# Loading the second tile's rows before the third chunk of weights, rounding the second chunk earlier, and starting the second softmax one step sooner

## The chip, the cores and the metric

The kernel runs on one core of a Trainium2 chip. The metric is the time of one execution in microseconds (us) on the device. Engines are named as the profile does or by their full names: PE (TensorE, matrix products), DVE (VectorE), ACT (ScalarE), POOL (GpSimd), and SP (SyncE), which here only issues DMAs. Each engine works through its own list of instructions in order; an instruction that waits for a semaphore holds up everything behind it in its list.

## The reference

Three stages on 8192 tokens of width 192:

```python
def _attn_ref(x, weight_gen):            # x (2, 4096, 192), weight_gen (2, 4096, 8, 7)
    w = softmax(weight_gen, axis=-1)     # over 7 taps, per token and head
    x_pad = np.concatenate([zeros((B, 6, D)), x], axis=1)
    # out[s] = sum over k of w[s, head, k] * x_pad[s + k], per head of 24 channels
    ...
def _moe_ref(x, w_in, w_out):            # w_in (192, 2048), w_out (2048, 192)
    h = x @ w_in
    g = np.where(h > 0, h, np.exp(np.minimum(h, 0)) - 1)
    return g @ w_out
def _moe2_ref(x, w_in, w_out):           # the same shapes
    h = x @ w_in
    return (h * np.clip(h + 3, 0, 6) / 6) @ w_out
```

The output is `_moe2_ref(_moe_ref(_attn_ref(...)))`. All values are float32.

## The kernel before

**Tiles, phases, steps.** The tokens are worked in 16 tiles of 512 (4 rows for each of 128 partitions; a row is 192 values). Each tile passes through two phases, one for each pair of weight matrices. A phase has 16 steps, one for each 128 columns of the hidden width 2048. Step f makes h for its 128 hidden columns (`first_lower`, `first_upper`, lines L413 and L433), turns it into g, and four steps later (`LAG = 4`) multiplies g with w_out into the sums in `acc` (`tail_lower`, `tail_upper`, `main_lower`, `main_upper`, L446 to L475). h, pre, g_full, g_hi and g_lo each have four buffers (`RING = 4`), so the h of step f needs the g_full of step f - 4 to be done.

**Two numbers for one.** To keep accuracy every operand of TensorE is split into a rounded part (_hi) and a remainder (_lo). ScalarE rounds (`cut_weight`, `round_g`, `round_x`, `round_y`), and GpSimd subtracts to get the remainder (`cut_weight` L1259, `cut_g` L1265). One step in the first layer is: TensorE h; ScalarE negates and clips it (L728, only in the first 11 steps of the kernel; later VectorE clamps it, L1039); ScalarE exp (L716 or L719); VectorE g_full (`make_g`, L1048); ScalarE g_hi (L735); GpSimd g_lo (L1265); TensorE's second product, which needs g_hi and g_lo.

**Weights.** The weights are loaded once, in 8 chunks of 4 steps (chunks 0 to 3 for the first layer), through two staging slots. A chunk consists of four DMAs' worth of data: stage_in (256 KB), stage_tail (two of 64 KB and one of 128 KB) and stage_out (384 KB). It is rounded in four pieces; piece n belongs to chunk n // 4, and n % 4 says which: 0 in_hi/in_lo, 1 in_tail, 2 out_hi/out_lo, 3 out_tail. Pieces 0 to 7 (chunks 0 and 1) are rounded before the first step. For the others the table `cut_step` names the step, counted from the first phase, at which ScalarE rounds the piece and GpSimd makes its remainder. `load_chunk(c)` waits until GpSimd is through with the chunk that had the slot before (`stage_lo` at least 4(c - 1)).

**Convolution and softmax.** VectorE makes softmax and convolution of the tiles ahead between its other work: 20 numbered operations per tile (`convolve`, counted by the semaphore `att`). 0 and 1 subtract the maximum; then ScalarE does exp (`soften`); 2 to 5 normalize; 6 to 19 are the tap products (L995) and sums (L978, L985), the last two writing conv and conv_tail. For tile 0 GpSimd does three of the taps. For tile 1 the operands lie in PSUM: ScalarE copies the softmax weights there (`move_soft`, L768), and VectorE's operation 6 waits for this copy and for x. This happens during the first phase; the table `ops_at` says which operations stand behind which step. TensorE transposes the convolved tile at steps 10 to 12 (`x_ready_to_turn` waits for all 20 operations), and ScalarE and VectorE split it (`round_x`, `cut_x`) for the next phase.

**What sets the order.** Everything is written out by hand: each engine's list is the order of the calls in its block, and the tables above. SyncE's list is one queue for all loads: `load_gen(0)`, x of tile 0, chunks 0 and 1, `load_gen(1)`, chunk 2, `load_x(1)`, chunk 3 and so on. `load_x(1)` waits for the first tile's tap work, since x_tile is one buffer (`tap_pool` 4, `att` 17).

Of the kernel before, what the change touches and what calls it, by code (L numbers as in the profile page):

```python
# [55 lines left out]
def build_program(nc, x, weight_gen, w_in1, w_out1, w_in2, w_out2, out):  # L56
# [13 lines left out]
    chunks = steps // chunk_steps  # L70
# [17 lines left out]
    with ExitStack() as ctx:  # L88
# [6 lines left out]
        def sem(name):  # L95
# [54 lines left out]
                     for i in range(2)]  # L150
# [79 lines left out]

        cut_step = dict(zip(range(8, 8 * chunks), (2, 3, 4, 5, 6, 7, 8, 9, 10, 11, 12, 13, 15, 16, 17, 18,
                                                   20, 21, 22, 23, 26, 27, 40, 42)))

        def cuts_at(step):
            return [n for n, at in cut_step.items() if at == step]
# [49 lines left out]
        def row_of(t):  # L287
            return (t + edge) % tiles * tile_rows
# [12 lines left out]
        def _(sp):  # L301
            def by_step(ap):
                return ap.rearrange("p (c u k) -> p c u k", u=2, k=P)

            def load_chunk(c):

                layer, n, slot = c // chunks, c % chunks, c % 2
                hid = slice(n * chunk_cols, (n + 1) * chunk_cols)
                if c >= 2:
                    sp.wait_ge(stage_lo, 4 * (c - 1))  # L310
                done = stage_loaded[slot]
                sp.dma_start(stage_in[:, slot, :], w_in[layer][0:P, hid]).then_inc(done, 16)
                tail_rows = w_in[layer][P:d_model, hid]
                for u in range(2):
                    sp.dma_start(by_step(stage_tail[0:tail, slot, :])[:, :, u, :], by_step(tail_rows)[:, :, 1 - u, :]
                                 ).then_inc(done, 16)
                sp.dma_start(stage_tail[tail:P, slot, :], tail_rows).then_inc(done, 16)
                sp.dma_start(stage_out[:, slot, :, :],
                             w_out[layer][:, n * chunk_steps:(n + 1) * chunk_steps, :]
                             ).then_inc(stage_out_loaded[slot], 16)  # L320

            def load_gen(t):
                if not (isinstance(t, int) and t == 0):
                    sp.wait_ge(att, (t - 1) * ATT_OPS + ATT_GEN)
                sp.dma_start(gen[:, :], gen_rows[:, row_of(t):row_of(t) + tile_rows, :].rearrange("p r k -> p (r k)")
                             ).then_inc(gen_loaded, 16)
# [25 lines left out]
            load_chunk(0)  # L352
            load_chunk(1)
            load_gen(1)
            load_chunk(2)
            load_x(1)
            load_chunk(3)
            load_chunk(4)
            load_gen(2)
# [340 lines left out]
        def _(act):  # L700
# [64 lines left out]
            def move_soft(t, dst):  # L765

                act.wait_ge(att, t * ATT_OPS + 6)
                nc.scalar.activation(dst, soft[:, :], ACT.Copy).then_inc(soft_moved, 1)  # L768
# [64 lines left out]

            soften(0)
            move_soft(0, soft_first)
            for n in range(4):
                cut_weight(n)
            for part in range(4):
                round_x(0, 0, 1, part)
            for n in range(4, 8):  # L840
                cut_weight(n)

            def during_first(f):
                if f == 1:
                    soften(1)
                for n in cuts_at(f):
                    cut_weight(n)
                if f == 2:
                    move_soft(1, soft_second)
                if f == 12:  # L850
                    for part in range(3):
                        round_x(1, 0, 0, part)
                if f == 13:
                    round_x(1, 0, 0, 3)
# [77 lines left out]
        def _(dve):  # L932
# [213 lines left out]

            def ops_at(f):

                return {0: (0, 1), 2: (2, 3, 4, 5), 3: (6, 7), 4: (8, 9), 5: (10,), 6: (11, 12), 7: (13,),
                        8: (14, 15), 9: (16, 17), 10: (18, 19)}.get(f, ())  # L1150

            def second_ops(f):
# [219 lines left out]
```

## Time and profile before

| | us |
|---|---|
| median of 3 runs | 1171.1 (1170.37 to 1171.53) |
| the profiled execution | 1168.65 |
| its span, first to last instruction | 1166.9 |
| TensorE busy | 1151.5 (99%) |
| VectorE busy | 898.1 (77%) |
| GpSimd busy | 781.9 (67%) |
| ScalarE busy | 765.2 (66%) |

The span leaves out what lies around the instructions, 1.75 us in this execution. An engine is busy while an instruction of it runs; register, branch, semaphore and DMA-issuing instructions do not count. TensorE's granted clock is 0.999 of full speed over the execution.

The profile has several views. The chain of waits starts at the last instruction and goes back, at each step to what released it. The windows show the busy time of each engine in a stretch. The timeline lists the instructions in order of time; a bracket behind one says how long its engine had been idle before it, and what ended this.

### The profile page before, as it was taken

To read this page: it belongs to the slowest core of one execution; us is meant where nothing else is said; L and a number is where in the kernel's file an instruction comes from. 1 tells how busy PE (TensorE), PEld (TensorE's weight loads), DVE (VectorE), ACT (ScalarE), POOL (GpSimd) and SP (SyncE) were. 2 spreads that over 40 slices of the span, in tenths; PEclk is the share of its full clock that TensorE was granted. 3 is DMA by queue.
4 is the path that set the end of the run, shared out by engine and by line. 5 is a ranking of instruction groups with operands and counts; after the bars stand their busy time and mean duration, and the time that the engine had idled before them with its cause. 6 is when DMAs were issued, how large, how long until landed. Compare 5 with 4: busy or idle time off the path is not lost.

```text
span 1166.9 us, 26783 instructions
## 1 busy us (share of the span) xinstructions
PE 1151.5 (99%) x9788; PEld 925.2 (79%) x9788; DVE 898.1 (77%) x1302; ACT 765.2 (66%) x1324; POOL 781.9 (67%) x601
## 2 busy tenths in 40 slices
PE   7999999999999999999999999999999999999998
PEld 5777778888888888878888888888888878788886
DVE  6789787888878878788787878878788787876443
ACT  5875666666667666666666666666666666666665
POOL 7897676675756757566675766757567576666654
PEclk9999999999999999999999999999999999999999
DMA  7321111020100202011020110201001011000101
GB/s 201 103 68 38 12 32 48 15 65 0 52 26 13 65 0 65 13 31 47 0 78 0 31 47 13 65 0 51 27 13 51 13 31 47 27 14 0 29 1 41
DMA packets 61313, 43.03 MB, mean 37 GB/s; under 512 B 46948, under 2 KB 55266, under 8 KB 61280
## 3 DMA queue, kind: packets, MB, share of 16 engines
q1 hardware_dynamic: 61280, 42.60, 12.9%
q8 instruction: 20, 0.33, 0.1%
q14 instruction: 13, 0.11, 0.0%
HBM read 24.89 MB, written 6.29 MB: 27 GB/s over the span
## 4 chain that ended last, share of the span: by engine, by line
PE 94%; DVE 2%; POOL 2%; DMA 1%; ACT 1%; SPq 0%; issue 0%; DVEq 0%; POOLq 0%
PE h L413 43%; PE acc L465 29%; PE acc L446 19%; DMA x_tile<-in_x 1%; PE h L433 1%; DVE g_full L1048 1%; PE acc L475 1%; POOL g_lo L1265 1%; DVE tap L995 0%; PE acc L455 0%; DVE pre L1039 0%; POOL g_full L1306 0%; DVE acc L978 0%; POOL in_lo L1259 0%; ACT g_hi L735 0%
## 5 line engine op out<-in xcount | busy, mean ns | idle before, releaser
L1265 POOL TENSOR_TENSOR g_lo<-g_full,g_hi 128x512 fp32r<-128x512 f32 x511 | 715.4, 1402 | 371.8 <-ACT g_hi L735 369.3
L735 ACT ACTIVATE g_hi<-g_full 128x512 fp32r<-128x512 f32 x512 | 322.7, 630 | 112.4 <-PE acc L475 101.9
L1039 DVE TENSOR_SCALAR pre<-h 128x512 f32<-128x512 f32 x245 | 168.9, 689 | 132.8 <-PE h L433 131.8
L719 ACT ACTIVATE pre<-pre 128x512 f32<-128x512 f32 x245 | 155.0, 633 | 164.6 <-DVE pre L1039 161.6
L1052 DVE SCALAR_TENSOR_TENSOR g_full<-pre,h 128x512 f32<-128x512 f32 x256 | 174.9, 683 | 106.0 <-ACT pre L722 105.4
L722 ACT ACTIVATE pre<-h 128x512 f32<-128x512 f32 x256 | 152.5, 596 | 104.9 <-PE h L433 102.4
L413 PE MATMUL h<-feed_hi,in_lo 64*128 64x512 f32 x512 | 200.8, 392 | 2.9 <-DVE g_full L1048 2.9
L446 PE MATMUL acc<-g_lo,out_tail 64*128 64x512 f32 x508 | 201.1, 396 | 2.3 <-POOL g_lo L1265 2.3
L433 PE MATMUL h<-feed_tail,in_tail_hi 64*128 64x512 f32 x512 | 202.5, 396 | 0.0
L433 PE MATMUL h<-feed_hi,in_lo 64*128 64x512 f32 x512 | 200.6, 392 | 0.0
L413 PE MATMUL h<-feed_hi,in_hi 64*128 64x512 f32 x512 | 200.4, 391 | 0.0
L413 PE MATMUL h<-feed_lo,in_hi 64*128 64x512 f32 x512 | 200.4, 391 | 0.0
L413 PE MATMUL h<-feed_tail,in_tail_hi 64*128 64x512 f32 x512 | 200.4, 391 | 0.0
L433 PE MATMUL h<-feed_hi,in_hi 64*128 64x512 f32 x512 | 200.4, 391 | 0.0
L433 PE MATMUL h<-feed_lo,in_hi 64*128 64x512 f32 x512 | 200.3, 391 | 0.0
L455 PE MATMUL acc<-g_hi,out_tail 64*128 64x512 f32 x508 | 198.9, 391 | 0.9 <-DVE conv_tail L985 0.9
L455 PE MATMUL acc<-g_lo,out_tail 64*128 64x512 f32 x508 | 198.9, 392 | 0.0
L475 PE MATMUL acc<-g_lo,out_hi 64*128 64x512 f32 x508 | 198.8, 391 | 0.0
L465 PE MATMUL acc<-g_lo,out_hi 64*128 64x512 f32 x508 | 198.8, 391 | 0.0
L475 PE MATMUL acc<-g_hi,out_lo 64*128 64x512 f32 x508 | 198.8, 391 | 0.0
L475 PE MATMUL acc<-g_hi,out_hi 64*128 64x512 f32 x508 | 198.8, 391 | 0.0
L465 PE MATMUL acc<-g_hi,out_hi 64*128 64x512 f32 x508 | 198.8, 391 | 0.0
(132 smaller groups left out, 3282.8 us busy)
## 6 DMA issues: line engine op xcount, KB each, us to landing
x_tile<-in_x SPq DMA_DIRECT2D x13, 960.0 KB, 4.8
result<-o_tile SPq DMA_DIRECT2D x16, 384.0 KB, 2.5
stage_out<-in_moe_w_out SPq DMA_DIRECT2D x8, 384.0 KB, 4.3
stage_in<-in_moe_w_in SPq DMA_DIRECT2D x8, 256.0 KB, 2.9
gen<-in_weight_gen SPq DMA_DIRECT2D x16, 112.0 KB, 2.5
stage_tail<-in_moe_w_in SPq DMA_DIRECT2D x16, 64.0 KB, 3.1
stage_tail<-in_moe_w_in SPq DMA_DIRECT2D x8, 128.0 KB, 4.0
x_tile<-in_x SPq DMA_DIRECT2D x2, 384.0 KB, 3.4
```

Of the source, the lines that this page charges most:

```text
L413: mm = nc.tensor.matmul(h_bank[f % RING][:, :], weight[lower, layer, w], moving[feed][lower, :], start=part == 0, stop=False)
L433: mm = nc.tensor.matmul(h_bank[f % RING][:, :], weight[upper, layer, w], moving[feed][upper, :], start=False, stop=closes)
L446: mm = nc.tensor.matmul(acc_tail[acc][:, :], out_tail[lower, layer, f, :], (g_hi, g_lo)[part][lower, f % RING, :], start=f == 0 and part = ...
L455: mm = nc.tensor.matmul(acc_tail[acc][:, :], out_tail[upper, layer, f, :], (g_hi, g_lo)[part][upper, f % RING, :], start=False, stop=f == ...
L465: mm = nc.tensor.matmul(acc_main[acc][:, :], (out_lo, out_hi, out_hi)[part][lower, layer, f, :], (g_hi, g_hi, g_lo)[part][lower, f % RING, :],
L475: mm = nc.tensor.matmul(acc_main[acc][:, :], (out_lo, out_hi, out_hi)[part][upper, layer, f, :], (g_hi, g_hi, g_lo)[part][upper, f % RING, :],
L719: nc.scalar.activation(pre[:, slot, :], pre[:, slot, :], ACT.Exp).then_inc(pre_ready, 1)
L722: nc.scalar.activation(pre[:, slot, :], h_bank[slot][:, :], ACT.Relu, bias=0.5, scale=SIXTH).then_inc(pre_ready, 1)
L735: nc.scalar.activation(g_hi[:, f % RING, :], g_full[:, f % RING, :], ACT.Copy).then_inc(hi_ready, 1)
L1039: nc.vector.tensor_scalar(pre[:, f % RING, :], h_bank[f % RING][:, :], 0.0, None, ALU.min).then_inc(min_ready, 1)
L1052: nc.vector.scalar_tensor_tensor(out=g_full[:, slot, :], in0=pre[:, slot, :], scalar=1.0, in1=h_bank[slot][:, :], op0=ALU.min, op1=ALU.mul ...
L1265: nc.gpsimd.tensor_tensor(g_lo[:, slot, :], g_full[:, slot, :], g_hi[:, slot, :].bitcast(F32), ALU.subtract).then_inc(lo_ready, 1)
```

## The change

There are four edits. `load_x(1)` moves ahead of `load_chunk(2)` in SyncE's list. ScalarE rounds pieces 4 to 7 ahead of the four parts of `round_x(0, ...)` and no longer behind them. The exp of the second tile's softmax is issued behind step 0 and no longer behind step 1, and VectorE's operations 2 and 3 behind step 1 and no longer behind step 2. And in `cut_step` pieces 18 and 19 go from steps 12 and 13 to 13 and 14, and pieces 24 to 27 from steps 20 to 23 to steps 19 to 22.

```diff
--- before.py
+++ after.py
@@ -230,8 +230,8 @@
 
 
 
-        cut_step = dict(zip(range(8, 8 * chunks), (2, 3, 4, 5, 6, 7, 8, 9, 10, 11, 12, 13, 15, 16, 17, 18,
-                                                   20, 21, 22, 23, 26, 27, 40, 42)))
+        cut_step = dict(zip(range(8, 8 * chunks), (2, 3, 4, 5, 6, 7, 8, 9, 10, 11, 13, 14, 15, 16, 17, 18,
+                                                   19, 20, 21, 22, 26, 27, 40, 42)))
 
         def cuts_at(step):
             return [n for n, at in cut_step.items() if at == step]
@@ -352,8 +352,8 @@
             load_chunk(0)
             load_chunk(1)
             load_gen(1)
+            load_x(1)
             load_chunk(2)
-            load_x(1)
             load_chunk(3)
             load_chunk(4)
             load_gen(2)
@@ -833,15 +833,13 @@
 
             soften(0)
             move_soft(0, soft_first)
-            for n in range(4):
+            for n in range(8):
                 cut_weight(n)
             for part in range(4):
                 round_x(0, 0, 1, part)
-            for n in range(4, 8):
-                cut_weight(n)
 
             def during_first(f):
-                if f == 1:
+                if f == 0:
                     soften(1)
                 for n in cuts_at(f):
                     cut_weight(n)
@@ -1146,7 +1144,7 @@
 
             def ops_at(f):
 
-                return {0: (0, 1), 2: (2, 3, 4, 5), 3: (6, 7), 4: (8, 9), 5: (10,), 6: (11, 12), 7: (13,),
+                return {0: (0, 1), 1: (2, 3), 2: (4, 5), 3: (6, 7), 4: (8, 9), 5: (10,), 6: (11, 12), 7: (13,),
                         8: (14, 15), 9: (16, 17), 10: (18, 19)}.get(f, ())
 
             def second_ops(f):
```

SyncE's list, at its fourteenth place, from before (-) to after (+):

```order
 L318 DMA stage_out<-in_moe_w_out 128x4x192
 L325 DMA gen<-in_weight_gen 128x224
+L347 DMA x_tile<-in_x 128x1920
 L312 DMA stage_in<-in_moe_w_in 128x512
 L315 DMA stage_tail<-in_moe_w_in 64x2x128 x2
 L317 DMA stage_tail<-in_moe_w_in 64x512
 L318 DMA stage_out<-in_moe_w_out 128x4x192
-L347 DMA x_tile<-in_x 128x1920
 L312 DMA stage_in<-in_moe_w_in 128x512
```

The load of x_tile passed the DMAs of chunk 2 and nothing else.

ScalarE's list from the rounding of the first chunk to the first exponentials, from before (-) to after (+); L709 is `cut_weight`, L758 `round_x`, L728 and L716 the negation and exp of h, L763 the exp of the softmax:

```order
+L709 ACTIVATE in_hi<-stage_in 128x512
+L709 ACTIVATE in_tail_hi<-stage_tail 128x512
+L709 ACTIVATE out_hi<-stage_out 128x512
+L709 ACTIVATE out_tail<-stage_out 128x4x64
 L758 ACTIVATE feed_hi<-acc 128x512
 L758 ACTIVATE feed_tail<-acc 64x2x128 x2
 L758 ACTIVATE feed_again<-feed_tail 64x512
-L709 ACTIVATE in_hi<-stage_in 128x512
-L709 ACTIVATE in_tail_hi<-stage_tail 128x512
-L709 ACTIVATE out_hi<-stage_out 128x512
-L709 ACTIVATE out_tail<-stage_out 128x4x64
```

The four roundings of chunk 1 passed the four instructions of `round_x`. The softmax's exp, further on in the list, now stands ahead of the second negation.

VectorE's list from its softmax operations 0 and 1 of tile 1 to its first tap product, before:

```order
L956 TENSOR_REDUCE soft_max<-gen 128x32
L959 TENSOR_TENSOR soft<-gen,soft_max 128x224
L1048 SCALAR_TENSOR_TENSOR g_full<-pre,h 128x512 x2
L962 TENSOR_REDUCE soft_sum<-soft 128x32
L965 TENSOR_SCALAR soft_sum<-soft_sum 128x32
L968 RECIPROCAL soft_rec<-soft_sum 128x32
L971 TENSOR_TENSOR soft<-soft,soft_rec 128x224
L1048 SCALAR_TENSOR_TENSOR g_full<-pre,h 128x512
L995 TENSOR_TENSOR acc<-x_tile,acc 128x768
```

and after (two lines fewer stand above these in the file):

```order
L954 TENSOR_REDUCE soft_max<-gen 128x32
L957 TENSOR_TENSOR soft<-gen,soft_max 128x224
L1046 SCALAR_TENSOR_TENSOR g_full<-pre,h 128x512
L960 TENSOR_REDUCE soft_sum<-soft 128x32
L963 TENSOR_SCALAR soft_sum<-soft_sum 128x32
L1046 SCALAR_TENSOR_TENSOR g_full<-pre,h 128x512
L966 RECIPROCAL soft_rec<-soft_sum 128x32
L969 TENSOR_TENSOR soft<-soft,soft_rec 128x224
L1046 SCALAR_TENSOR_TENSOR g_full<-pre,h 128x512
L993 TENSOR_TENSOR acc<-x_tile,acc 128x768
```

The sum and the addition of the softmax passed the second g_full. TensorE's list is the same in both kernels.

## Rows read from the trace of the kernel before

**Rows 1.** The page's chain of work that ended last, by engine.

```profile
PE 94%; DVE 2%; POOL 2%; DMA 1%; ACT 1%; SPq 0%; issue 0%; DVEq 0%; POOLq 0%
```

**Rows 2.** Windows, all engines: stretch; length, busy us and instructions by engine.

```profile
15.90:44.30 28.40, 24.47 (x180) 18.01 (x178) 23.36 (x33) 24.58 (x49) 23.01 (x22) 1.00 0.48 137
44.30:100.00 55.70, 53.46 (x457) 43.76 (x459) 43.71 (x66) 39.56 (x71) 47.98 (x39) 1.00 0.23 70
100.00:1150.00 1050.00, 1050.00 (x9014) 845.12 (x9012) 815.58 (x1180) 687.58 (x1181) 693.77 (x524) 1.00 0.11 30
```

**Rows 3.** Timeline, TensorE: start, length (us), engine, line, op, [idle before <-releaser].

```profile
18.38 0.40 PE L433 MATMUL h<-feed_again,in_tail_lo 64*128 64x512 f32 x1
...
30.18 0.49 PE L413 MATMUL h<-feed_hi,in_lo 64*128 64x512 f32 x1 [2.26 <-DVE g_full L1048]
...
42.81 0.39 PE L465 MATMUL acc<-g_hi,out_hi 64*128 64x512 f32 x1
43.04 0.40 PE L465 MATMUL acc<-g_lo,out_hi 64*128 64x512 f32 x1
44.37 0.50 PE L455 MATMUL acc<-g_hi,out_tail 64*128 64x512 f32 x1 [0.93 <-DVE conv_tail L985]
...
56.58 0.39 PE L433 MATMUL h<-feed_lo,in_hi 64*128 64x512 f32 x1
...
57.24 0.49 PE L446 MATMUL acc<-g_lo,out_tail 64*128 64x512 f32 x1 [0.27 <-POOL g_lo L1265]
...
80.16 0.49 PE L446 MATMUL acc<-g_lo,out_tail 64*128 64x512 f32 x1 [0.44 <-POOL g_lo L1265]
...
90.80 0.50 PE L446 MATMUL acc<-g_lo,out_tail 64*128 64x512 f32 x1 [1.47 <-POOL g_lo L1265]
```

**Rows 4.** Timeline, VectorE, first phase.

```profile
12.16 0.97 DVE L1009 TENSOR_TENSOR h<-h,g_full 128x768 f32<-128x768 f32 x1
...
27.70 0.96 DVE L995 TENSOR_TENSOR acc<-x_tile,acc 128x768 f32<-128x768 f32 x1 [1.82 <-DMA x_tile<-in_x]
...
33.67 0.69 DVE L1048 SCALAR_TENSOR_TENSOR g_full<-pre,h 128x512 f32<-128x512 f32 x1 [0.35 <-ACT pre L716]
...
43.90 0.41 DVE L985 TENSOR_TENSOR conv_tail<-acc,tap 128x256 f32<-128x256 f32 x1
```

**Rows 5.** Timeline, SyncE: issues of DMAs.

```profile
8.26 0.59 SPq L318 DMA_DIRECT2D stage_out<-in_moe_w_out  x1
...
16.71 0.33 SPq L312 DMA_DIRECT2D stage_in<-in_moe_w_in  x1
```

**Rows 6.** Chain in order of time; then stage_out loads (L318) to landing, 0-60 us.

```profile
19.73 7.86 DMA x_tile<-in_x
...
DMA to landing us min/median/max: 3.7/4.8/6.0
```

**Rows 7.** Timeline, ScalarE, first phase.

```profile
15.16 0.60 ACT L758 ACTIVATE feed_hi<-acc 128x512 fp32r<-128x512 f32 x1 [3.92 <-PE acc L648]
...
19.11 0.60 ACT L728 ACTIVATE pre<-h 128x512 f32<-128x512 f32 x1
...
22.19 0.37 ACT L763 ACTIVATE soft<-soft 128x224 f32<-128x224 f32 x1
...
25.32 0.36 ACT L768 ACTIVATE acc<-soft 128x224 f32<-128x224 f32 x1 [0.61 <-DVE soft L971]
```

**Rows 8.** Timeline, GpSimd, rounding remainder of the first piece of chunk 1.

```profile
17.82 1.30 POOL L1259 TENSOR_TENSOR in_lo<-stage_in,in_hi 128x512 fp32r<-128x512 f32 x1 [1.14 <-ACT in_hi L709]
```

**Rows 9.** Timeline, ScalarE and GpSimd, at step 12.

```profile
50.50 0.61 ACT L709 ACTIVATE out_hi<-stage_out 128x512 fp32r<-128x512 f32 x1
...
54.64 1.30 POOL L1259 TENSOR_TENSOR out_lo<-stage_out,out_hi 128x512 fp32r<-128x512 f32 x1
```

**Rows 10.** Timeline, VectorE and GpSimd, second phase.

```profile
77.44 1.51 DVE L995 TENSOR_TENSOR conv<-x_tile,soft 128x768 f32<-128x768 f32 x1
...
86.62 2.10 POOL L1259 TENSOR_TENSOR in_lo<-stage_in,in_hi 128x512 fp32r<-128x512 f32 x1
```

## The prediction

> **What bounds the kernel now.** I read four views in this order. The chain that ended last says that 94% of the span is TensorE work [rows 1], so a gain must be time in which TensorE has nothing to do. The windows say where that is: it is idle for 28.40 - 24.47 = 3.93 us between 15.9 and 44.3 us, for 55.70 - 53.46 = 2.24 us from there to 100 us, and for nothing at all from 100 to 1150 us, at a granted clock of 1.00 throughout [rows 2]. Nine tenths of the kernel thus run at TensorE's own pace, and what is won ahead of 100 us stays won: everything later only moves forward. TensorE's timeline shows the stops [rows 3]. Its matmuls run in pairs on the two halves of its rows, and a pair that finds its data starts 0.23 us after the one before (42.81 to 43.04). So a stop costs the gap between two starts less 0.23, 0.16 more than the bracket shows at the two where I have both starts. They are: 30.18, waiting for VectorE's g_full, 2.26 + 0.16 = 2.42 us; 44.37, for VectorE's last sum of the second tile's convolution, 1.33 - 0.23 = 1.10 us; 57.24, for GpSimd's g_lo, 0.66 - 0.23 = 0.43 us; and 80.16 and 90.80, again for g_lo, 0.60 and 1.63 us.
>
> VectorE's rows tell why the first two stops exist [rows 4]. After 25.88 us it has nothing to do until the second tile's x lands, and starts the first tap product at 27.70, 1.82 us later. From there to the end of conv_tail at 43.90 + 0.41 = 44.31 us it works through 14 products and sums and the g_full of seven steps in between, 16.6 us with no gap over 0.35 us. TensorE passes 44.37 only when that list is done. So the list's start sets the end of this stretch.
>
> **Part 1: x ahead of the third chunk.** The x load was issued at 19.73 and took 7.86 us [rows 6]. It stood behind chunk 2, whose first transfer waits for GpSimd's fourth rounding remainder (out at 16.71 us [rows 5]). Ahead of chunk 2 it waits only for the first tile's sums; the later of its two conditions is the add that ends at 12.16 + 0.97 = 13.13 us [rows 4]. It is issued there, and even at 7.86 us it lands at 21.1 us. It thus ends no wait any more. What is late next is the second softmax: the copy of soft on ScalarE at 25.32 [rows 7].
>
> What is queued behind it pays at most this. Chunk 2 is issued from 16.71 as before, 3.6 us after x, since SyncE waits for GpSimd and not for its own queue. If its first pieces had to wait for x's last byte at 21.1 us and then took 3.7 us, the fastest of the larger pieces [rows 6], they would be in at 24.8, and ScalarE wants them about a microsecond before that, ahead of the soft copy: 0 to 1.0 us. Before, both transfers shared the queue and chunk 2 was in time; I take 0.
> The Trainium skill speaks against this edit ("DMA: Bandwidth & Descriptors", section "Queues, rings and completion order"): descriptors of one issuing engine's row are consumed in ring order on each DMA engine, so bytes put ahead delay all bytes behind. By that rule the sum would be up to 1.0 us smaller, by the rows it is not, as x leads by 3.6 us. The trace shows only the other order, x behind chunk 2 at 7.86 us; no row here has x alone.
>
> **Part 2: the second chunk's roundings before round_x.** ScalarE sits idle for 3.92 us before feed_hi at 15.16 and then does four roundings (last one done at 19.11) before negate_h [rows 7]. The first h was ready at 18.38 + 0.40 = 18.78 us [rows 3]. Moved ahead, the roundings need chunk 1: its last piece is issued at 8.26 and the slowest such load took 6.0 us [rows 5, 6], so 14.3 us at worst, with two roundings of at most 0.61 [rows 9] behind it, 15.5 us: a cost of 0 to 0.3 us to feed_hi. With the median 4.8 us they are done by 14.3 and cost nothing, which I take. Negate_h then starts at 18.82 instead of 19.11: **0.29 us** for all that follows it. GpSimd, which waited 1.14 us for the first of these roundings at 17.82 [rows 8], also runs 1.1 us ahead until its first g_lo. If chunk 1 landed a microsecond later than the 6.0, round_x and all of TensorE would be that much later.
>
> **Part 3: softmax one step sooner.** Exp of the second softmax ran at 22.19; it now follows the first exp of h, at about 18.82 + 0.60 + 0.60 = 20.0 us, where its input, from VectorE's two operations ahead of the first g_full, should be there. It costs 0.37 us of ScalarE's queue ahead of the second negate_h, and gives the same back two steps later. Before, VectorE's four small operations had their result on ScalarE 25.32 - 22.19 = 3.13 us after this exp was started; now one more g_full (0.69) stands among them, so they are through at 20.0 + 3.13 + 0.69 = 23.8 us. The soft copy then no longer waits its 0.61 us: it stands where ScalarE's own list puts it, 25.32 - 0.61 - 0.29 = 24.42, done at 24.78 us (0.36 later). The first tap product starts at 24.8 instead of 27.70: **2.9 us** from parts 1 to 3 together. Bounds: 1.8 (only x's wait goes) to 3.2.
> Does the list stay 16.6 us long? Its two gaps of 0.35 are waits for ScalarE's exp behind the previous g_full, the same loop as before. TensorE must supply h in time: at 30.18 it loses 2.26 us for a g_full that now comes 2.9 earlier, so that stop vanishes; without it TensorE would be at the gate at 43.04 + 0.23 - 2.42 = 40.85 us or sooner, and the list ends at 24.8 + 16.6 = 41.4. So 44.37 becomes 41.5.
>
> **Part 4: pieces 18, 19 a step later, 24 to 27 a step earlier.** At 50.50 ScalarE rounds piece 18 just before round_x, and at 54.64 GpSimd takes 1.30 us for its remainder between the g_lo of steps 12 and 13; TensorE waits for the latter at 57.24 [rows 3, 9]. Both leave this place: 0.6 and 1.3 us off a chain that was 0.43 us late, plus 0.1 for TensorE's slower restart: **0.5 us** (0 to 0.5). Piece 19's move makes chunk 6 load one step later while piece 24 is wanted one step earlier. A step has ten pairs of matmuls, 2.3 us; the slack shrinks by two steps, and ScalarE stalls if it is gone. The slowest large piece took 6.0 us [rows 6], and from piece 19 (step 14) to piece 24 (step 19) there are five steps, 11 us. I take nothing.
> For 24 to 27 the conflict of two engines counts [rows 10]. At 77.44 VectorE's product of x_tile and soft took 1.51 us where the one of 27.70 (same size, soft in PSUM) took 0.96, and at 86.62 a GpSimd remainder took 2.10 where another took 1.30: a collision costs VectorE about 0.55 us or GpSimd 0.8. The long remainder now falls on step 21, beside the softmax product, and step 23 has none. I count one collision of VectorE more and two less on a stretch where it has few pauses: **0.4 us** off the stops at 80.16 and 90.80; bounds -0.8 (one more for GpSimd) to +2.2 (both stops gone, 0.60 + 1.63).
> The Trainium skill ("SBUF — State Buffer", section "Who interferes with whom") says that a VectorE instruction with two SBUF inputs and a GpSimd instruction that reads SBUF exclude each other for a whole instruction, and issue order decides. The row of 86.62 agrees (0.80 us over 1.30, a little less than such a product's 0.96). By it the whole of part 4's second half is a matter of alignment, which is the first and the last rival below.
>
> **Sum.** 2.9 + 0.5 + 0.4 = 3.8 us off the profiled execution's 1168.65 us (span 1166.9 and 1.75 around it), which gives 1164.85. That execution is 2.45 us below the median of the runs, 1171.1, so the time I forecast is 1171.1 - 3.8 = 1167.3 us.
>
> **Rivals.**
> More: with the new alignment the stops at 80.16 and 90.80 go too. 2.9 + 0.5 + 2.2 = 5.6, 1165.5 us. For it: GpSimd's steps 22 to 24 are relieved. Against: pieces 28 and 29, beside which the worst stop lies, don't move.
> Less: another wait takes the place of x. The stop of 30.18 turns into a stop for g_lo, which stands behind piece 8 on GpSimd, and GpSimd, busy for 23.01 of 28.40 us there [rows 2], sets the pace. Then only x's own 1.8 us, less the 0.8 of one GpSimd collision, and part 4's 0.5 stand: 1.5 us, 1169.6. Against: its g_lo follow g_full by way of ScalarE, which comes 2.9 earlier.
> Nothing: x comes early but the loop of exp, g_full and h sets the pace anyway: 1171.1. Against: at 30.18 TensorE waits for a g_full that stands directly behind the wait for x.
> Slower: GpSimd's shifted stream meets VectorE's two-operand instructions of steps 16 to 31 (ten) more often, and each time a g_lo comes 0.8 us later, which TensorE waits for as at 90.80. It takes five more than before to eat 3.8 us; if all ten cost TensorE 0.8, less the 2.2 of the two stops already there, that is 5.8 - 3.4 = 2.4 us slower, 1173.5. Against: GpSimd has remainders beside few of them, since only pieces 20 to 29 fall there, and g_lo has slack in most steps (two stops in sixteen).
>
> **Chances.** Forecast 0.63, more 0.14, less 0.14, nothing 0.04, slower 0.05. About 0.2% (2.3 us) is what a measurement of this kernel can tell from no change. The first two are faster by more than that, and a part of the third: faster 0.79, same 0.16, slower 0.05. The range runs from the larger rival's gain with half a microsecond of spread of the runs (1165.0) to the smaller's with none (1169.7).
>
> **What would show it.** The x load issued near 13.2 us and no wait of VectorE for x; the first tap product near 24.8; no TensorE stop near 30; conv_tail done near 41.4 and TensorE through the gate just after; no stop at step 13's g_lo; one or two stops left between 75 and 90 us; nothing idle from 97 us on. It is wrong if the tap list starts early and the gate still stands after 43 us, if feed_hi starts after 15.3, or if the last two stops together exceed 3 us.

## The result, and the profile after

The changed kernel takes 1163.79 us (median of 5 runs, 1163.29 to 1164.61), the kernel before 1170.37 (5 runs, 1168.27 to 1171.53). The ratio is 0.9949, 95% interval 0.9936 to 0.9962: 6.0 us faster, between 4.4 and 7.5 (the two medians lie 6.6 us apart). The forecast was 1167.3 us, within 1165.0 to 1169.7, and 3.8 us faster. So the direction was right and the time fell 1.2 us below the range. A second comparison gave 1164.15 against 1169.51 us, ratio 0.9955 (0.9941 to 0.9969).

The two profiled executions lie closer together: 1168.65 before, 1163.79 after, 4.9 us. From the page of the changed kernel (span; busy time by engine; the chain that ended last):

```profile
span 1162.0 us, 26783 instructions
...
PE 1150.0 (99%) x9788; PEld 925.7 (80%) x9788; DVE 896.9 (77%) x1302; ACT 765.1 (66%) x1324; POOL 783.5 (67%) x601
...
PE 94%; DVE 3%; POOL 2%; ACT 1%; issue 0%; DMA 0%; DVEq 0%
```

TensorE has the same instructions in a span shorter by 4.9 us: its idle time fell from 15.4 to 12.0 us, and its busy time reads 1.5 us less (1151.5 before). The chain has lost its 1% of DMA: no load is on it any more. The windows of the same three stretches, to set beside [rows 2] (length, then busy us of TensorE, its weight loads, VectorE, ScalarE, GpSimd; granted clock):

```profile
15.90:44.30 28.40, 26.75 (x214) 20.79 (x214) 22.61 (x35) 23.89 (x47) 25.41 (x24) 1.00 0.41 122
44.30:100.00 55.70, 54.69 (x461) 45.39 (x459) 47.82 (x67) 39.95 (x72) 49.05 (x38) 1.00 0.23 70
100.00:1150.00 1050.00, 1050.00 (x9018) 845.82 (x9016) 811.96 (x1178) 688.67 (x1184) 694.79 (x524) 1.00 0.11 30
```

TensorE is idle for 28.40 - 26.75 = 1.65 us in the first stretch (before 3.93), 1.01 in the second (2.24), none in the third. Its timeline after, to set beside [rows 3]:

```profile
29.20 0.50 PE L446 MATMUL acc<-g_lo,out_tail 64*128 64x512 f32 x1 [0.17 <-POOL g_lo L1263]
...
40.97 0.49 PE L455 MATMUL acc<-g_hi,out_tail 64*128 64x512 f32 x1 [0.92 <-DVE conv_tail L983]
...
76.68 0.49 PE L446 MATMUL acc<-g_lo,out_tail 64*128 64x512 f32 x1 [0.65 <-POOL g_lo L1263]
...
86.12 0.50 PE L446 MATMUL acc<-g_lo,out_tail 64*128 64x512 f32 x1 [0.32 <-POOL g_lo L1263]
...
90.87 0.50 PE L446 MATMUL acc<-g_lo,out_tail 64*128 64x512 f32 x1
```

The stops of 30.18 and 57.24 us are gone. The gate, TensorE's first matmul that needs the whole list of tap products and sums (40.97, before 44.37), stands 3.4 us earlier. Behind 75 us three smaller stops stand where two stood; the third has no bracket, but this matmul starts 0.44 us behind the one before it (90.43 us), 0.2 more than in an even run. A stop for g_full that the prediction's list leaves out, 0.65 us at 23.06 us before, is still there with 0.56 us at 22.32. The links of the chain up to the gate, from the timeline:

```profile
12.47 0.63 ACT L709 ACTIVATE in_hi<-stage_in 128x512 fp32r<-128x512 f32 x1 [1.12 <-DMA stage_tail<-in_moe_w_in]
...
13.28 0.33 SPq L347 DMA_DIRECT2D x_tile<-in_x  x1
...
14.73 0.60 ACT L758 ACTIVATE feed_hi<-acc 128x512 fp32r<-128x512 f32 x1 [0.27 <-PE acc L648]
...
18.37 0.60 ACT L728 ACTIVATE pre<-h 128x512 f32<-128x512 f32 x1 [1.72 <-PE h L433]
...
19.54 0.38 ACT L763 ACTIVATE soft<-soft 128x224 f32<-128x224 f32 x1
...
23.88 0.34 ACT L768 ACTIVATE acc<-soft 128x224 f32<-128x224 f32 x1
...
24.31 0.96 DVE L993 TENSOR_TENSOR acc<-x_tile,acc 128x768 f32<-128x768 f32 x1
...
40.50 0.41 DVE L983 TENSOR_TENSOR conv_tail<-acc,tap 128x256 f32<-128x256 f32 x1
```

The load of x is issued at 13.28 us and in at 18.0 (4.7 us to landing, 7.86 in the kernel before [rows 6]). The early roundings end a little before feed_hi, which waits only 0.27 us. The negation waits 1.72 us for the first h and for no rounding. The softmax copy has no bracket, nor has the first tap product. The list of 14 products and sums runs from 24.31 to 40.50 + 0.41 = 40.91: 16.6 us, as before [rows 4].

**Where the 4.9 us of the traces come from.** Three marks suffice: the transposes of the first tile (L648) and the two copies of y behind the first and second phase. Timeline of the kernel before:

```profile
14.47 0.66 PE L648 MATMUL acc<-identity,conv 128*128 128x128 f32 x4
...
71.43 0.60 ACT L776 ACTIVATE y_raw<-acc 128x512 f32<-128x512 f32 x1
108.77 0.58 ACT L776 ACTIVATE y_raw<-acc 128x512 f32<-128x512 f32 x1
```

and after:

```profile
14.04 0.65 PE L648 MATMUL acc<-identity,conv 128*128 128x128 f32 x4
...
67.68 0.60 ACT L776 ACTIVATE y_raw<-acc 128x512 f32<-128x512 f32 x1
104.34 0.58 ACT L776 ACTIVATE y_raw<-acc 128x512 f32<-128x512 f32 x1
```

| stretch | before | after | gained |
|---|---|---|---|
| to the transposes | 14.47 | 14.04 | 0.43 |
| transposes to gate | 29.90 | 26.93 | 2.97 |
| gate to first y | 27.06 | 26.71 | 0.35 |
| first to second y | 37.34 | 36.66 | 0.68 |
| second y to the end | 1058.1 | 1057.7 | 0.4 |

The second line is parts 1 to 3 of the forecast (2.9), the third and fourth are part 4 (0.5 + 0.4 forecast, 1.03 found). The first and the last vary as much between executions of one kernel, as the experiments show. So 4.0 us of the traces' difference belong to the edits, close to the forecast's 3.8. What is left, the 2 us up to the comparison's 6.0, was the question for the chip.

### The profile page after: what moved, and what is told of

It reads as the page before. It is cut to its first block, busy times and chain, and to the rows that moved or that the text cites. A ratio compares the mean times of both kernels' runs of the same rounds, so it can differ in the third digit from the quotient of the medians.

```text
span 1162.0 us, 26783 instructions
## 1 busy us (share of the span) xinstructions
PE 1150.0 (99%) x9788; PEld 925.7 (80%) x9788; DVE 896.9 (77%) x1302; ACT 765.1 (66%) x1324; POOL 783.5 (67%) x601
## 4 chain that ended last, share of the span: by engine, by line
PE 94%; DVE 3%; POOL 2%; ACT 1%; issue 0%; DMA 0%; DVEq 0%
PE h L413 43%; PE acc L465 29%; PE acc L446 19%; POOL g_lo L1263 1%; PE h L433 1%; DVE g_full L1046 1%; PE acc L475 1%; DVE tap L993 1%; PE acc L455 0%; ACT g_hi L735 0%; DVE h L1007 0%; DVE acc L976 0%; DVE pre L1037 0%; DVE tap L1004 0%; ACT pre L716 0%
## 5 line engine op out<-in xcount | busy, mean ns | idle before, releaser
L455 PE MATMUL acc<-g_hi,out_tail 64*128 64x512 f32 x508 | 198.9, 392 | 0.9 <-DVE conv_tail L983 0.9
L446 PE MATMUL acc<-g_hi,out_tail 64*128 64x512 f32 x508 | 198.9, 391 | 0.0
```

What stands on the lines that cost most here:

```text
L446: mm = nc.tensor.matmul(acc_tail[acc][:, :], out_tail[lower, layer, f, :], (g_hi, g_lo)[part][lower, f % RING, :], start=f == 0 and part = ...
L455: mm = nc.tensor.matmul(acc_tail[acc][:, :], out_tail[upper, layer, f, :], (g_hi, g_lo)[part][upper, f % RING, :], start=False, stop=f == ...
```

## Experiments: one edit at a time

All times are medians, with the ratio to runs of the kernel before that were timed beside them. Two theories stood against each other. **A**: the edits meet in one chain of fixed lengths; one trace tells all. **B**, later sharpened to **C**: the load of x lands at another time in each execution, and a long stop has a further price.

**x alone.**

```diff
             load_gen(1)
+            load_x(1)
             load_chunk(2)
-            load_x(1)
```

> The kernel before with load_x(1) ahead of load_chunk(2) and nothing else. Theory A (the four edits meet in one chain; the tap list of VectorE starts when both x and the soft copy are there): VectorE's wait for x goes, but the soft copy ends at 25.7 us and the g_full before it at 25.9, so the first tap product starts at 25.9 instead of 27.70 and the kernel is 1.8 us faster. Theory B (x alone sets the time, and how late it lands differs from execution to execution, so that the median holds more than one trace shows): 3 us or more faster, and a spread of the runs of 1.3 us or less against 3.3 us of the kernel before.

1166.4 us (7 runs, 1166.12 to 1167.23) against 1170.03 (30 runs, 1167.59 to 1173.11), ratio 0.9967 (0.9954 to 0.998): 3.6 us, between 2.3 and 5.4. Timeline:

```profile
24.89 0.36 ACT L768 ACTIVATE acc<-soft 128x224 f32<-128x224 f32 x1 [0.61 <-DVE soft L971]
...
25.38 0.95 DVE L995 TENSOR_TENSOR acc<-x_tile,acc 128x768 f32<-128x768 f32 x1
```

The soft copy waits its 0.61 us for the normalization as in [rows 7], and the tap product follows at 25.38. With the transposes at 14.04 in this execution that is the place A gave (25.9 less 0.4). So A has the mechanism and B the size: twice the 1.8 us read from one trace, which lies below the interval. The standard deviation of the runs fell from 1.4 us to 0.4.

**The softmax alone** (`if f == 0: soften(1)`, operations 2 and 3 behind step 1).

> The kernel before with the second softmax's exp and its operations 2 and 3 one step sooner and nothing else. Theory A: x still lands at 27.6 us, so nothing changes, 0.0 us (within 0.5). Theory B: 0 as well, with the spread of the kernel before.

1169.62 us, ratio 0.9998 (0.9988 to 1.0007): nothing, as expected. Its trace, of the slowest of the 12 runs (1173.21 us), shows another size of the wait. The load of x took 9.5 us (the line of its DMA issues, x_tile alone):

```profile
DMA to landing us min/median/max: 9.5/9.5/9.5
```

and the first tap product waited until 29.39 us for it.

**The second chunk's roundings alone** (`for n in range(8)` ahead of `round_x`).

> The kernel before with the roundings of pieces 4 to 7 ahead of round_x and nothing else. Theory A: g_full of the first steps 0.3 us sooner, x unchanged, so 0 to 0.3 us faster. Rival: chunk 1 lands late in some executions and holds feed_hi: up to 0.5 us slower, with feed_hi after 15.3 us.

1169.71 us, ratio 0.9999 (0.9989 to 1.0008): nothing. The chain that it shortens ends in the wait for x.

**The table alone.**

```diff
-... 10, 11, 12, 13, 15, 16, 17, 18, 20, 21, 22, 23, 26, 27, 40, 42
+... 10, 11, 13, 14, 15, 16, 17, 18, 19, 20, 21, 22, 26, 27, 40, 42
```

> The kernel before with the new cut_step table and nothing else. Theory A (the differences of the two traces between the gate and 110 us, 0.35 + 0.68 us, come from the table): 1.0 us faster. Rival (they come from how VectorE and GpSimd happen to meet at the shifted times): anything between 0.5 slower and 1.0 faster, with the stop at 57.2 us gone and the two later ones other than in the changed kernel.

1169.33 us, ratio 0.9994 (0.9985 to 1.0002): not told from nothing. From the gate to the first y its trace took 26.70 us, as the changed kernel's, where the traces with the old table took 27.04 to 27.08: this 0.35 us is the table's. From the first to the second y it took 36.71 us, and seven traces with the old table took 37.3 to 37.6. The eighth, of the kernel with the chunk alone, did not:

```profile
71.60 0.60 ACT L776 ACTIVATE y_raw<-acc 128x512 f32<-128x512 f32 x1
108.30 0.58 ACT L776 ACTIVATE y_raw<-acc 128x512 f32<-128x512 f32 x1
```

36.70 us, with the old table. So the 0.6 to 0.7 us of this stretch usually come with the table, but they hang on how the instructions happen to meet, and can be had without it.

The tap list of the kernel with the table alone was longer than any so far. Timeline:

```profile
27.99 0.96 DVE L995 TENSOR_TENSOR acc<-x_tile,acc 128x768 f32<-128x768 f32 x1 [2.58 <-DMA x_tile<-in_x]
...
30.46 0.79 PE L413 MATMUL h<-feed_hi,in_lo 64*128 64x512 f32 x1 [3.02 <-DVE g_full L1048]
...
46.07 0.41 DVE L985 TENSOR_TENSOR conv_tail<-acc,tap 128x256 f32<-128x256 f32 x1
```

46.07 + 0.41 - 27.99 = 18.5 us. In the kernel with the chunk alone the same list started 0.12 us earlier:

```profile
27.87 0.96 DVE L993 TENSOR_TENSOR acc<-x_tile,acc 128x768 f32<-128x768 f32 x1 [2.29 <-DMA x_tile<-in_x]
...
30.35 0.49 PE L413 MATMUL h<-feed_hi,in_lo 64*128 64x512 f32 x1 [2.73 <-DVE g_full L1046]
...
44.06 0.41 DVE L983 TENSOR_TENSOR conv_tail<-acc,tap 128x256 f32<-128x256 f32 x1
```

44.06 + 0.41 - 27.87 = 16.6 us. The windows tell the difference. TensorE of the kernel with the table alone (length, busy us and matmuls, granted clock):

```profile
20.00:27.40 7.40, 6.74 (x47) 1.00 0.90 264
27.40:29.40 2.00, 0.04 (x2) 0.99 0.90 212
29.40:36.10 6.70, 5.63 (x26) 0.50 0.03 9
36.10:46.00 9.90, 9.54 (x81) 1.00 0.36 107
```

and of the kernel with the chunk alone, the third of these:

```profile
29.40:36.10 6.70, 5.75 (x48) 1.00 0.00 1
```

The granted clock fell to 0.50, its lower level of 1.2 GHz, inside the stop of 3.02 us, when the engine had been idle for about 2 us (it stopped at 27.44, and the window up to 29.40 still reads 0.99). It stayed there for 6.8 us, 1.1 of them still in the stop: 26 matmuls ran where 48 ran otherwise. The list took 1.9 us longer. What made the clock fall in the one and not in the other was not tried by itself: these are two executions side by side.

## Experiments: one edit taken back

**The changed kernel with x behind chunk 2 again.**

> The changed kernel with load_x(1) back behind load_chunk(2); the other three edits stay. Theory A (one chain): the tap list starts at 27.6 or later as before, so only the table's part is left, 0.5 to 1.0 us faster than before. Theory C (TensorE's long stop near 30 us lets its clock fall to the lower level in some executions, which costs about 1.9 us beyond the stop): the same median, a spread of 3 us or more, and if the profiled execution is one with the lower clock, a stretch of about 6.8 us at 0.50 behind 29 us.

1168.67 us (11 runs, 1167.33 to 1171.35), ratio 0.9996 (0.9987 to 1.0005). Without x's edit 4.5 us of 5.4 are lost. In the trace the tap list started at 27.70 and took 17.4 us, with the clock at its lower level for 3.4 us. The soft copy had been ready over 3 us before (the wait for x is 3.37 us, against 1.82 [rows 4]).

**Softmax back** and **table back**.

> The changed kernel with the second softmax's exp and operations 2 and 3 back where they were. Theory A: the soft copy waits for VectorE's normalization again, about 1.0 us later than in the changed kernel (25.38 against 24.31 us for the first tap product, as with x ahead alone), so 1.0 us slower than the changed kernel: about 1164.8. If softmax does not matter once x is ahead: 1163.8.

> The changed kernel with the old cut_step table. Theory A: the stop at g_lo of step 13 is back (0.4 us) and the two stops between 75 and 92 us are those of before (0.6 and 1.6 us), 1.0 us slower than the changed kernel: about 1164.8. Rival (the table's gain hangs on how the instructions happen to meet): within 0.3 us of the changed kernel, 1163.8.

1165.20 us, ratio 0.9962 (0.9948 to 0.9976), and 1165.03, ratio 0.996 (0.9947 to 0.9974), against 1164.15 of the changed kernel timed beside them: 1.05 and 0.9 us. The intervals overlap; it is the traces that carry these two. Without the table the stop of 0.27 us at g_lo of step 13 is back at 53.78, and the stretch from y to y is 37.36 us again. Without the softmax edit the tap list starts at 26.25 us, 11.7 us behind the transposes (14.56), and in the changed kernel 10.3 us behind them. But 0.66 us of these 1.4 are this execution's and not the edit's. VectorE's subtraction stands ahead of the edit in both lists, and here it ran among GpSimd's remainders and held the first g_full:

```profile
17.93 2.88 DVE L957 TENSOR_TENSOR soft<-gen,soft_max 128x224 f32<-128x224 f32 x1
20.85 0.69 DVE L1046 SCALAR_TENSOR_TENSOR g_full<-pre,h 128x512 f32<-128x512 f32 x1
```

In the changed kernel:

```profile
17.41 0.86 DVE L957 TENSOR_TENSOR soft<-gen,soft_max 128x224 f32<-128x224 f32 x1
19.67 0.69 DVE L1046 SCALAR_TENSOR_TENSOR g_full<-pre,h 128x512 f32<-128x512 f32 x1 [1.40 <-ACT pre L716]
```

With x alone the list started 11.3 us behind the transposes. So once x is ahead, the softmax's edit and the chunk's roundings together bring it 1.1 us sooner. No run takes the roundings back from the changed kernel, so how the 1.1 us divide is not measured. The runs without the softmax edit also spread over 3.0 us although x is ahead, so the wait for x is not the only source of width.

**The changed kernel again.**

> The changed kernel itself, for a second trace and its spread on the same chip. Theory C: 1163.8 us, all runs within 1.5 us of each other, since neither x's landing nor a stop of 2 us or more is left on the path; the granted clock stays at the upper level from its rise near 10 us to the end. If the spread is as wide as that of the kernel before (over 3 us), C is wrong.

1164.15 us (1163.50 to 1164.60). All marks up to 104 us lie within 0.03 us of the first trace. C's expectation held: the ten runs of the changed kernel lie within 1.3 us, where the kernel before spreads over 3 to 6.

**The kernel before again, twice.**

> The kernel before itself, for a second trace. Theory C: its runs spread over 3 us or more, and x lands somewhere between 27.5 and 29.5 us; where TensorE's stop near 30 us is 3 us or longer, the granted clock falls to 0.50 behind it for some microseconds. Theory A alone: a trace like the first within 0.5 us.

> The kernel before once more. Theory C: if the stop near 30 us has 2.8 us of idle time or more, the clock falls behind it and the tap list takes 17.4 us or more; if it has 2.7 or less, the list takes 16.6 us and the clock holds. x lands between 27.5 and 29.5 us.

1170.54 (1168.55 to 1171.95), ratio 0.9998, and 1170.37 us (1168.05 to 1171.65), ratio 1.0005. In the first the list started at 28.07 and took 16.6 us. In the second it started at 27.32, earlier than in any other, and TensorE's idle time was short, yet the clock fell. Its timeline, and the window that holds the end of the stop and the work behind it:

```profile
29.79 0.79 PE L413 MATMUL h<-feed_hi,in_lo 64*128 64x512 f32 x1 [2.35 <-DVE g_full L1048]
```

```profile
29.60:32.90 3.30, 3.11 (x14) 0.50 0.00 0
```

The list took 17.3 us. So my expectation of a limit between 2.7 and 2.8 us of idle time was wrong: the clock held through a stop of 2.73 us and fell with one of 2.35. The stop's length alone does not decide, and what else does is not settled here. The clock fell in four of the seven traces in which x was issued at 19.7 us, and in none of the twelve in which x was ahead.

The runs without a kept trace have their mean granted clock on record. A fall of 3.4 us takes 0.0015 off the mean of an execution (an estimate, 3.4 x 0.50 / 1167); in the traces that held, the mean is 0.999 or more. So a mean of 0.998 or less tells a fall, though not its place, and one of 0.999 can hide a short one:

| kernels | runs | mean clock 0.998 or less |
|---|---|---|
| before: timed beside the experiments, and the two repetitions | 115 | 46 |
| chunk, softmax, table alone; changed, x back | 47 | 29 |
| x behind chunk 3 | 6 | 6 |
| x ahead, warm-up as it was | 55 | 0 |
| x ahead, shorter warm-up | 15 | 5 |

In the 92 runs of the kernel before that were timed beside the experiments, the 39 with the lower mean took 1.1 us longer than the 53 others (1.4 us when each is set against the runs timed with it). Two fifths of the runs at 1.1 to 1.4 us make about 0.5 us of the average, an estimate that may hold some longer waits as well.

**x even later** (behind chunk 3).

> The kernel before with load_x(1) behind load_chunk(3) as well. SyncE issues x near 25 us, so it lands near 30.5 and the tap list starts there, 2.5 us later than the 28.0 us of the mean trace before. Theory A (the list takes 16.6 us from its start whatever its start): 2.5 us slower than before, 1172.5. Theory C (a longer stop lets the clock fall to 0.50, seen to add 0.8, 1.4 and 1.9 us to the list in three traces; the kernel before has it in part of its executions): a stretch at 0.50 behind the stop, the list 17.4 to 18.5 us long, and 3 to 4 us slower than before, 1173.5.

1174.90 us (1174.08 to 1175.96), ratio 1.0043 (1.003 to 1.0057): 5.6 us slower than the 1169.32 of the kernel before beside it. x landed at 30.8, the stop was 5.95 us, the clock fell for 6.8 us and the list took 17.6 us. The tap list started 3.2 us later than in the first trace, and the fallen clock added 1.0; the rest of the 5.6 us is not accounted for by this trace, whose execution was 1174.08, the fastest of its kernel. The longer stop brought the clock down in all six runs.

| kernel, x issued at 19.7 us | list starts | list takes | at 0.50 |
|---|---|---|---|
| before, three traces | 27.70, 28.07, 27.32 | 16.6, 16.6, 17.3 | 0, 0, 3.4 |
| chunk alone | 27.87 | 16.6 | 0 |
| softmax alone | 29.39 | 18.0 | 6.8 |
| table alone | 27.99 | 18.5 | 6.8 |
| changed, x back | 27.70 | 17.4 | 3.4 |

The ends of the list are on average at 45.30 us, 1.0 us later than the 44.31 of the trace on which I worked, and 4.4 us later than the 40.92 of the changed kernel. With the table's 1.0 us that makes 5.4, the difference of the second comparison. But this agreement is worth little: the kernel before's own three ends average 44.55, only 0.2 us later than the first, and one of the seven is that of the slowest run of its kernel. With these three traces and the two of the changed kernel, of 5.8 us 3.6 lie ahead of the gate, 1.0 between it and the second y, and 1.2 in the even stretch behind, where no edit reaches.

## Experiments: the warm-up and the last pieces

**The shorter warm-up.** The 0.43 us ahead of the transposes come from TensorE's first matmuls. TensorE's windows from 9.6 to 11.2 us (length, busy us, in brackets the matmuls begun, granted clock), of the kernel before:

```profile
9.60:11.20 1.60, 1.60 (x10) 1.00 0.97 219
```

and of the changed kernel:

```profile
9.60:11.20 1.60, 1.60 (x14) 1.00 1.05 252
```

The granted clock reads 1.00 in both, so only the counts tell them apart: 14 matmuls where 10 ran, 0.11 us each against 0.16. In the changed kernel's execution TensorE came to its full pace sooner, and the transposes, behind these matmuls in its queue, could start 0.43 us earlier. The code is the same in both. Without its last two groups (`WARM_AT` up to (12, 3)):

> The changed kernel without the last two groups of warm-up matmuls (three and two pairs, after the 13th and 18th count of att). In the first trace of the kernel before the clock rose at 11.39 us and the transposes started at 14.47, behind the warm-up; where it rose at 10.1 to 10.5 they started at 14.04. If the warm-up delays the transposes in executions where the clock rises late: 0.1 to 0.3 us faster in the median than the changed kernel and a smaller spread. If it does not matter: 0.0. If the clock falls for want of work: 1 us or more slower, with a stretch at 0.50 behind 15 us.

1165.37 us (1164.19 to 1167.78), ratio 0.996 (0.9946 to 0.9974). No gain can be told and the spread is not smaller. In one of its five runs (1167.78 us) and in four of the ten of the next kernel with the shorter warm-up (1168.1 to 1168.7, the others 1166.0 to 1167.4) the mean granted clock was 0.997, and in none of the 55 with the full one: leaving out the two groups costs the clock in some executions. None of these was traced. The start differs from execution to execution (transposes between 13.98 and 14.65 us); it belongs to the two executions, not to the change.

**Pieces 24 to 31 later.** All eight into the third phase, and the same with the shorter warm-up:

> The changed kernel with pieces 24 to 31 at steps 32, 33, 35, 36, 38, 39, 41 and 43 (the third phase) and so none left at steps 19 to 27. If the stops at 76.7, 86.1 and 90.9 us come from GpSimd's remainders meeting VectorE's two-operand work: all three gone, 0.91 + 0.58 + 0.31 = 1.8 us faster than the changed kernel, 1162.0. If the third phase cannot take them: new stops between 100 and 130 us and no gain or a loss.

> The changed kernel with both: pieces 24 to 31 in the third phase and the shorter warm-up. The sum of the two: 1.8 to 2.1 us faster than the changed kernel, 1161.8, if both work.

1166.42, ratio 0.9962 (0.9948 to 0.9975), and 1167.37 us, 0.9973 (0.9963 to 0.9982): no better than the changed kernel. The stops at 76.7, 86.1 and 90.9 us are gone, but new ones of 1.00 and 0.42 us stand at 99.0 and 108.8.

**Four and five pieces later.**

> The changed kernel with pieces 28 to 31 at steps 37, 39, 41 and 43 (before: 26, 27, 40, 42). If the stops at 86.1 and 90.9 us come from pieces 28 and 29 meeting VectorE's products: both gone, 0.8 us faster than the changed kernel, 1163.2. If the steps 37 to 43, where GpSimd and VectorE also meet, can't take them: new stops between 100 and 135 us, no gain.

> The changed kernel with piece 27 at step 37 and pieces 28 to 31 at 38, 40, 42 and 44. As the kernel with four late pieces, and the stop at 76.7 us shorter by the 0.73 us of piece 27: 1.0 to 1.5 us faster than the changed kernel, 1162.7. If the third phase can't take them: no gain, as with all eight late.

1165.23, ratio 0.996 (0.9947 to 0.9973), and 1165.87 us, ratio 0.9967 (0.9954 to 0.998). With four late the stop at 76.8 us stays and those at 86.1 and 90.9 are gone. With five late, TensorE was never idle between 67.6 and 103 us, but then it was, for 1.21 us:

```profile
67.60:103.00 35.40, 35.40 (x306) 1.00 0.12 35
103.00:175.40 72.40, 71.19 (x608) 1.00 0.13 38
```

and its timeline says for what:

```profile
113.81 0.50 PE L413 MATMUL h<-feed_hi,in_lo 64*128 64x512 f32 x1 [0.49 <-POOL in_tail_lo L1257]
```

It reached weights whose remainder GpSimd had yet to make. I had put the pieces too late.

**Five pieces spread, and three pieces late.**

> The changed kernel with pieces 24, 25, 26 as there (steps 19, 20, 21) and 27 to 31 at steps 30, 34, 37, 40 and 42. If the stops between 75 and 92 us are conflicts with the pieces at steps 22, 26 and 27, and the two waits for weights of the kernel with five late pieces came from pieces 29 and 31 at steps 40 and 44: no stop between 68 and 103 us (1.3 us), none at 113 or 123, 1162.8. If steps 30 and 34 conflict as those did: a new stop between 90 and 105 us and no gain.

> The changed kernel with pieces 27, 28, 29 at steps 36, 37, 38 and 30, 31 at 40, 42 as there. As the other: 1.3 us faster than the changed kernel, 1162.8, if GpSimd has room at steps 36 to 38; it gets 3.3 us of remainders more in three steps, so a stop near 110 us of up to 1.5 us would take it all back.

With piece 27 at step 30 and 28 at 34: 1166.16 us, 0.9967 (0.9955 to 0.9979), and new stops of 0.55 and 1.31 us at 94.3 and 104.7. With 27, 28, 29 at steps 36, 37 and 38: 1164.17 us (1163.83 to 1165.15), 0.995 (0.9936 to 0.9964). Its windows:

```profile
68.00:103.60 35.60, 35.60 (x306) 1.00 0.13 36
103.60:175.00 71.40, 71.12 (x610) 1.00 0.13 41
175.00:1096.00 921.00, 921.00 (x7902) 1.00 0.11 30
```

0.28 us are idle behind the gate's stop where the changed kernel has about 1.0 (35.40 - 34.38 in its window from 67.6 to 103 us). From gate to third y it took 133.1 us, the changed kernel 134.2 and 134.1. The trace is 1.0 us better; the times cannot tell it, since this execution began 0.4 us later and ran its even stretch at a pace that cost another 1.1. None of these four placings beats the changed kernel beyond the interval.

## Why the prediction was right and where it was wrong

- **TensorE's idle time ahead of 100 us is what can be won.** Right. Nothing is idle from 100 us on in either kernel.
- **Part 1, x.** The wait went, x was issued at 13.28 (forecast 13.13), and what was late next was the soft copy. Chunk 2 was not held up: its first rounding at 23.36 has no bracket, so nothing was paid of the 0 to 1.0 us allowed for it. x itself came in 4.7 us where I had allowed 7.86.
- **Part 2.** Right in the trace: feed_hi was not delayed, and the negation is at 18.37, which is the 18.82 of the forecast less the 0.43 of the earlier start. GpSimd's wait of 1.14 us went. What this edit is worth by itself once x is ahead no run tells.
- **Part 3.** Softmax's exp at 19.54 (forecast 20.0 less 0.43), first tap product at 24.31 (24.8 less 0.43), list 16.6 us, gate 2.97 us earlier counted from the transposes (2.9). Two details were missed: near 30 us a stop of 0.17 us for g_lo is left, and the normalization took 0.39 us where it had taken 1.35, so it was done sooner than forecast; the soft copy stands where ScalarE's list puts it all the same.
- **Part 4, pieces 18 and 19.** The stop is gone; 0.35 us in the trace for 0.5.
- **Part 4, pieces 24 to 27.** 0.68 us for 0.4, within its bounds, with the exception of the kernel with the chunk alone, which had it without the table. In the kernels without pieces at steps 22 to 27 the stops vanish. That fits the stops being collisions of VectorE and GpSimd, but also that GpSimd has less to do ahead of its g_lo, and no run tells the two apart. That collisions happen the lengths show; an example from the changed kernel's timeline:

```profile
82.81 1.30 POOL L1257 TENSOR_TENSOR in_lo<-stage_in,in_hi 128x512 fp32r<-128x512 f32 x1
83.08 1.84 DVE L993 TENSOR_TENSOR tap<-x_tile,soft 128x768 f32<-128x768 f32 x1
...
84.07 2.00 POOL L1263 TENSOR_TENSOR g_lo<-g_full,g_hi 128x512 fp32r<-128x512 f32 x1
```

VectorE's product started 0.27 us behind GpSimd's remainder, ended 0.9 us late (1.84 for 0.95), and GpSimd's next instruction then took 2.00 for 1.30. It fits what the Trainium skill says ("SBUF — State Buffer", section "Who interferes with whom"): each excludes the other for a whole instruction. It may be why moving pieces mostly moves the stops, which is argued and not shown.
- **The sum, the step that failed.** I took 3.8 us off the median 1171.1, and 6.0 were gained. The mis-sized term is that of parts 1 to 3, 2.9 us. I priced it from one trace, as if its wait for x of 1.82 us were what every execution pays; its bound of 3.2 left out that x may land later, and the sum had no term for TensorE's clock, which may fall in the stop. What the runs showed in its place: x's edit alone, worth 1.8 us by the trace, gave 3.6 (2.3 to 5.4); the list started between 27.3 and 29.4 us over seven traces; and the clock fell in at least 46 of 115 runs of the kernel before, but in none of 55 with x ahead and the full warm-up. I also treated the 2.45 us between the profiled execution and the median as if the change could not touch them. In part it does, as runs with a fallen clock are the longer ones. The sizes stay rough. Of the 2.2 us between forecast and gain about 0.5 are the clock's and 0.1 part 4's; how the rest divides between later landings of x and the varying pace of the even stretch is open. The medians of the kernel before itself lay between 1169.3 and 1171.4 us from one comparison to the next.
- **Rivals.** "More" came nearest by size (5.6) but not by cause: the stops behind 75 us were not gone. "Less", "nothing" and "slower" did not happen.

## What to carry to other kernels

A wait for a load read from one trace is one draw; if the load lands late while others share its queue, bound it upwards, and look at the spread of the runs: width that the change would remove can be gain. When such a wait stops TensorE for 2 us or more, as here, add a term for the clock, and look at the mean granted clock of every run for how often it falls. An edit that meets others in one chain can be worth nothing alone and be worth something once the main wait is gone: the softmax's and the chunk's here, 1.1 us together. What to remove first is read from what ends last.

## What the runs showed of the hardware

- TensorE's granted clock fell to 0.50 (1.2 GHz) at the stop near 30 us in five of eight traced executions with x at its old place or later, for 3.4 or 6.8 us, and the list was 0.7 to 1.9 us longer in them. The stops were 2.35 to 5.95 us long; in four of the five the clock fell inside the stop, after 2 to 3 us of it, and in the changed kernel with x back (2.82 us) 1.0 us behind it. It held through stops of 2.26, 2.44 and 2.73 us. The Trainium skill ("TensorE: Matmul & The Clock Gate", section "What's actually happening") has the lower level as the default, which activity releases. The rows agree: the clock came back to 1.00 in the work behind the stop (36.10 us in the windows of the table alone).
- The load of x (960 KB) took 7.5 to 9.5 us behind chunk 2 and 4.6 to 4.8 us ahead of it. Behind chunk 3, issued at 25.1 us, it took 5.7.
- VectorE's normalization of the softmax (128x224) took 0.39 us in the changed kernel and 1.35 in the kernel before, and its subtraction between 0.39 and 2.88 us over these traces, for the same number of elements.
- The thirteen tiles in which TensorE is never idle took 920.5 to 922.5 us in these traces, whatever the kernel. In two traces of the kernel before they differ by 1.6 us.
